# Batch 0 of a spectral mixer: filters held whole in SBUF, V spread by matmul, weights split in pieces and later, stores issued by ScalarE

## The chip, the core and the metric

The kernel runs on one core of one Trainium2 chip. A core has TensorE (PE: matmuls; PEld is its weight load), VectorE (DVE), ScalarE (ACT), GpSimd (POOL) and SyncE (SP), which here only issues DMAs; each executes its own instructions in order and waits on semaphores. The metric is the device time of one execution in microseconds (us).

## What is computed

Three layers over x of 4 batches x 3136 tokens x 256 channels, all in float32:

```python
X = np.fft.rfft(x, axis=1)                         # spectral filter over the tokens
y = np.fft.irfft(X * (filt_r + 1j * filt_i), n=3136, axis=1)
u = y + ((y.transpose(0, 2, 1) @ U) @ V).transpose(0, 2, 1)   # U: 3136 x 32, V: 32 x 3136
z = u + np.maximum(u @ moe_w1, 0) @ moe_w2         # 256 -> 1024 -> 256
n = (z - z.mean(-1)) / np.sqrt(z.var(-1) + 1e-6) * g_ln
out = z + np.maximum(n @ moe2_w1, 0) @ moe2_w2
```

## The kernel before

**The transform.** The FFT over 3136 = 56 x 56 tokens is done in three stages of matmuls, each 14 pairs long (`PAIRS`): *columns* (x to `a_scr` in DRAM), *frequencies* (`a_scr` to `c_scr`: a forward matmul x, a multiplication by the filter, an inverse matmul c) and *rows* (`c_scr` to `tokens_scr`, and at the same time the product with U, `t_bank`). A stage reads what the stage before stored for all pairs, so between stages SyncE waits until all stores have landed (`all_stored`). Matmuls are float32; where TensorE is the bound, an operand is split in a rounded part hi and a rest lo (type float32r) and a product is three matmuls (`three`, L104).

**Order of the work.** Batch 0 goes first and alone (`first_batch`, one function per engine). Then comes the chunk loop: 25 chunks of 512 tokens, `t` from 0 to 25, each with 16 places. Chunk t does the first layer `a` in places 0 to 7 and chunk t-1 the second layer `b` in places 8 to 15; into the places a written-out plan (`plan`, L176) puts the transforms of batches 1 to 3. Batch 1's 14 columns lie at places 0 to 13 of t = 0. In each stage a column takes sums in one bank (`s_bank`), ScalarE copies them out (`sums_out`, L562) into one of two slots `b_out`, and SyncE stores them two places later (`transform`, L456).

**Batch 0 in detail, before.** In the columns stage SyncE loads x (`load_x`), waits for ScalarE's copy of pair i and issues its store (L401 and L402), and every third pair also loads a slice of the middle matrix (`load_w`) and the filters of a pair (`load_f`, L361); three slots hold filters, and the real part is loaded twice, at partitions 0 and 64, the imaginary part once. Then V is loaded four times into 128 partitions (L407), ScalarE rounds it in one instruction (L527), GpSimd takes the rest in one (L684), and the same for V's tail.

In the frequency stage of pair i: TensorE makes x (L928) into bank 2 + i % 2; VectorE multiplies (`multiply`, L750: `direct`, and two halves of `cross`); GpSimd adds direct and cross (L692, `y_ready`); TensorE makes c (L936); ScalarE copies (L534); SyncE stores (L428). TensorE's program has x(i+1) ahead of c(i), and x(i+1) waits for `multiplied` of pair i-1. SyncE's loop:

```python
for i in range(PAIRS):
    load_w(i + 3); load_a(i + 3); load_f(i + 3)       # 1, 1 and 6 DMAs, where they exist
    if i == PAIRS - 3: ...                            # four weight matrices, 1 MB each (L425)
    sp.wait_ge(c_copied, i + 1)
    sp.dma_start(c_units[0][i], ...)                  # L428
```

In the rows stage ScalarE rounds pair i+1 (L540), then copies pair i out (L549); VectorE takes the rest (L783, `c_split`); TensorE runs `last_stage` (L947); SyncE loads and stores. At i = 1, 4, 7 and 10 VectorE also rounds a whole weight matrix (L790) and GpSimd takes its rest (L701); the third is first scaled by the gain (L698). All four are in `w_parts` before the chunk loop begins; SyncE waits for that before it loads the first tokens (L500).

**In the chunk loop** `rest_of_hidden` (L823) is VectorE's rest of each hidden block, `take_first` (L840) adds and takes statistics, `normalise` (L855) ends with L871. SyncE stores the column of place g-2 and loads the x of place g+4 (`transform`).

Of the kernel before, what the change touches and what calls it, by code (L numbers as in the profile page):

```python
# [6 lines left out]
F32 = mybir.dt.float32  # L7
# [49 lines left out]
def dft_middle():  # L57
# [5 lines left out]
    for u in range(H):  # L63
# [15 lines left out]
        if u == 0:  # L79
            nyquist = (-1.0) ** n2[:, 0]  # L80
            fwd[0, :, 1, 0, 0] = nyquist
            inv[0, 0, 0, 0], inv[1, 0, 0, 0] = 1, nyquist
# [107 lines left out]
A_IN, A_OUT, A_FILTERS, A_W, A_DIRECT, A_CROSS, A_PARTS = 6, 4, 3, 6, 3, 2, 3  # L190
# [11 lines left out]
def filter_loads(i):  # L202
    return 6 if i else 13


def filter_count(slots, n, first):

    return 16 * sum(filter_loads(k % PAIRS) for k in range(first + (n - first) % slots, n + 1, slots))


def spectral_mixer(nc, x, filt_r, filt_i, U, V, w1_a, w2_a, gain, w1_b, w2_b,
# [11 lines left out]
    with ExitStack() as ctx:  # L223
# [12 lines left out]
        with ExitStack() as first_ctx:  # L236
            pre = Memory(nc, first_ctx, "pre")
            a_direct = pre.slots("direct", [Q, 2 * D], n=A_DIRECT)
            a_in, a_out = pre.slots("in", [P, 2 * D], n=A_IN), pre.slots("out", [P, 2 * D], n=A_OUT)
            a_part_hi, a_part_lo = (pre.slots(n, [P, 2 * D], F32R, A_PARTS) for n in ("part_hi", "part_lo"))  # L240
            raw = pre.slots("raw", [128, D * FF // 128], n=4)
            v_raw, v_tail_in = pre.sb("v_raw", [128, FULL]), pre.sb("v_tail_in", [128, 2, 128])
            a_f, a_w = pre.slots("f", [Q, 2, 2, D], n=A_FILTERS), pre.slots("w", [Q, 2, W], n=A_W)
            a_cross = pre.slots("cross", [Q, 2 * D], n=A_CROSS)
            u_raw = pre.sb("u_raw", [P, H * RANK])
            w_turned, w_1, w_4 = (pre.sb(n, [P, P]) for n in ("w_turned", "w_1", "w_4"))
# [7 lines left out]
        b_f = mem.slots("f", [Q, 2, 2, D], n=FILTERS)  # L254
# [4 lines left out]
        tokens = mem.slots("tokens", [128, NT, D], n=4)  # L259
# [6 lines left out]
        v_loaded, tail_cleared, tail_loaded = mem.sem("v_loaded"), mem.sem("tail_cleared"), mem.sem("tail_loaded")  # L266
        raw_loaded, gains_loaded = mem.sems("raw_loaded", 4), mem.sem("gains_loaded")
        v_rounded, v_split, matrix_scaled, matrix_rounded, matrix_split = (mem.sem(n) for n in (
            "v_rounded", "v_split", "matrix_scaled", "matrix_rounded", "matrix_split"))
# [5 lines left out]
        a_f_loaded, a_w_loaded = mem.sems("a_f_loaded", A_FILTERS), mem.sems("a_w_loaded", A_W)  # L275
# [25 lines left out]

        def sums(n):
            return sum_bank[n % 2][:].rearrange("p (i d) -> p i d", d=D)
# [6 lines left out]
        def _(sp):  # L310
            def load_filter(f, i, done):
# [3 lines left out]
                by_r, by_i = (filt[0:R * H, :].rearrange("(p v) d -> p v d", v=R) for filt in (filt_r, filt_i))  # L315
                for part, by_p, at in ((0, by_r, 0), (0, by_r, IM), (1, by_i, 0)):
                    low, high = f[at:at + H, part], f[at + H:at + R, part]
                    if i:
                        one(low, by_p[:, 2 * i:2 * i + 2, :])
                        one(high, by_p[:, R - 2 * i:R - 2 * i - 2:-1, :])  # L320
                        continue
                    one(high[:, 0:1], by_p[:, H:H + 1, :])
                    one(high[:, 1:2], by_p[:, R - 1:R, :])
                    if part == 0 and at == 0:
                        one(low, by_p[:, 0:2, :])
                        continue
                    one(f[at + 1:at + H, part], by_p[1:H, 0:2, :])
                    one(f[at:at + 1, part, 1, :], by_p[0:1, 1, :])
                    one(f[at:at + 1, part, 0, :], signs if part else filt_r[N // 2:N // 2 + 1, :])
# [26 lines left out]
            def first_batch():  # L356
# [4 lines left out]
                def load_f(i):  # L361
                    wait(sp, multiplied, i - A_FILTERS + 1)
                    load_filter(a_f[i % A_FILTERS], i, a_f_loaded[i % A_FILTERS])
# [29 lines left out]
                sp.dma_start(u_raw[:], U.rearrange("(p m) r -> p (m r)", m=H)).then_inc(u_loaded, 16)  # L393
# [15 lines left out]
                sp.wait_ge(tail_cleared, 1)  # L409
                for k in range(4):  # L410
                    for low in range(2):
                        sp.dma_start(v_tail_in[k * RANK:(k + 1) * RANK, low, low * REST:(low + 1) * REST],
                                     V[:, FULL:N]).then_inc(tail_loaded, 16)
                all_stored(PAIRS)
                for i in range(A_FILTERS):
                    load_a(i)
                for i in range(PAIRS):
                    n = PAIRS + i
                    if i + A_FILTERS < PAIRS:
                        load_w(i + A_FILTERS)  # L420
                        load_a(i + A_FILTERS)
                        load_f(i + A_FILTERS)
                    if i == PAIRS - 3:
                        for m, (matrix, k) in enumerate(((w1_a, KB), (w2_a, M), (w1_b, KB), (w2_b, M))):
                            sp.dma_start(raw[m][:].rearrange("p (k n) -> p k n", k=k),  # L425
                                         matrix.rearrange("(k p) n -> p k n", p=128)).then_inc(raw_loaded[m], 16)
                    sp.wait_ge(c_copied, i + 1)
                    sp.dma_start(c_units[0][i], a_out[n % A_OUT][:].rearrange("p (u d) -> p u d", u=2)).then_inc(a_out_stored[n % A_OUT], 16)  # L428
# [3 lines left out]
                for i in range(PAIRS):  # L432
# [3 lines left out]
                    sp.wait_ge(rows_copied, i + 1)  # L436
                    sp.dma_start(token_rows[0][i], a_out[n % A_OUT][:]).then_inc(a_out_stored[n % A_OUT], 16)
# [18 lines left out]
            def transform(g):  # L456
# [20 lines left out]
                if g + 4 in FREQUENCIES:  # L477
# [10 lines left out]
                    elif k == 0:  # L488
                        sp.wait_ge(pads_cleared, A_FILTERS + FILTERS)
                    load_filter(b_f[k % FILTERS], i, f_loaded[k % FILTERS])  # L490
# [7 lines left out]

            first_batch()
            sp.wait_ge(matrix_split, 4)  # L500
            load_tokens(0)
            for g in range(-4, 0):
                transform(g)
            for t in range(CHUNKS + 1):
                for p in range(PLACES):
                    transform(PLACES * t + p)
                    c = t + 1
                    first_of_batch = c % PER_BATCH == 0 and c < CHUNKS - 1
                    if c < CHUNKS and p == (7 if first_of_batch else 1):
                        if first_of_batch:  # L510
                            all_out_stored(3 * PAIRS * (c // PER_BATCH))
                        load_tokens(c)
# [7 lines left out]
        def _(act):  # L520
            def first_batch():
# [4 lines left out]
                act.wait_ge(v_loaded, 16 * 4)  # L526
# [596 lines left out]
```

## Time and profile before

| what | us |
|---|---|
| median of 3 runs | 1500.18 (1497.37 to 1501.04) |
| the profiled execution, its own time | 1499.63 |
| its span | 1497.8 |
| TensorE busy | 1397.6 (93% of the span) |
| VectorE busy | 714.1 (48%) |
| ScalarE busy | 514.2 (34%) |
| GpSimd busy | 374.6 (25%) |

The span is the time from the first to the last recorded instruction of one execution; around it lie 1.8 us that the device time counts too. Busy time of an engine is the sum of its instructions' durations; engines work side by side, so the sums say nothing of what the end waited for. That is seen in the windows (busy time of each engine in a stretch), the timeline (instructions in order of time, with the idle time before them and what ended it) and the chain of work that ended last.

### The profile page before, as it was taken

To read this page: it belongs to the slowest core of one execution; us is meant where nothing else is said; L and a number is where in the kernel's file an instruction comes from. 1 tells how busy PE (TensorE), PEld (TensorE's weight loads), DVE (VectorE), ACT (ScalarE), POOL (GpSimd) and SP (SyncE) were. 2 spreads that over 40 slices of the span, in tenths; PEclk is the share of its full clock that TensorE was granted. 3 is DMA by queue.
4 is the path that set the end of the run, shared out by engine and by line. 5 is a ranking of instruction groups with operands and counts; after the bars stand their busy time and mean duration, and the time that the engine had idled before them with its cause. 6 is when DMAs were issued, how large, how long until landed. Compare 5 with 4: busy or idle time off the path is not lost.

```text
span 1497.8 us, 21867 instructions
## 1 busy us (share of the span) xinstructions
PE 1397.6 (93%) x8770; PEld 1231.8 (82%) x8770; DVE 714.1 (48%) x1293; ACT 514.2 (34%) x929; POOL 374.6 (25%) x287
## 2 busy tenths in 40 slices
PE   5464689999999999999999999999999999999998
PEld 1233568998988898999988989989889898998998
DVE  1345425665443445775344456674344444444443
ACT  2212344434334434434334434343342212222222
POOL 1424234554222224542221225442220000000000
PEclk8676689999999999999999999999999999999999
DMA  8596334433323324432323343441320000000000
GB/s 259 143 270 192 109 117 142 135 91 96 115 68 121 109 84 129 139 109 61 103 80 97 115 116 106 124 119 44 121 70 15 29 29 29 29 1 29 22 15 22
DMA packets 93877, 142.43 MB, mean 95 GB/s; under 512 B 13112, under 2 KB 57096, under 8 KB 93648
## 3 DMA queue, kind: packets, MB, share of 16 engines
q1 hardware_dynamic: 93776, 141.03, 31.9%
q8 instruction: 70, 1.15, 0.3%
q14 instruction: 31, 0.25, 0.1%
HBM read 89.60 MB, written 51.38 MB: 94 GB/s over the span
## 4 chain that ended last, share of the span: by engine, by line
PE 90%; DMA 4%; DVE 2%; ACT 1%; issue 1%; SPq 1%; POOL 0%; ACTq 0%; DVEq 0%; POOLq 0%
PE all_bank L105 15%; PE all_bank L106 15%; PE all_bank L107 15%; PE all_bank L1041 12%; PE all_bank L1042 12%; PE all_bank L1043 12%; PE all_bank L1018 3%; DVE pre_part_lo L783 1%; DMA a_scr<-pre_out 1%; DMA pre_in<-a_scr 1%; PE all_bank L954 1%; PE all_bank L953 1%; PE all_bank L1057 1%; PE all_bank L936 1%; PE all_bank L928 1%
## 5 line engine op out<-in xcount | busy, mean ns | idle before, releaser
L1041 PE MATMUL all_bank<-all_w_parts,all_hidden_hi 128*128 128x256 f32 x1568 | 444.6, 284 | 0.0
L1042 PE MATMUL all_bank<-all_w_parts,all_hidden_lo 128*128 128x256 f32 x1568 | 440.5, 281 | 0.0
L1043 PE MATMUL all_bank<-all_w_parts,all_hidden_hi 128*128 128x256 f32 x1568 | 440.2, 281 | 0.0
L636 ACT ACTIVATE all_hidden_hi<-all_bank 128x512 fp32r<-128x512 f32 (+1 forms) x400 | 235.8, 590 | 536.5 <-PE all_bank L107 536.2
L826 DVE SCALAR_TENSOR_TENSOR all_hidden_lo<-all_bank,all_hidden_hi 128x512 fp32r<-128x512 f32 (+1 forms) x400 | 271.7, 681 | 309.8 <-ACT all_hidden_hi L636 308.4
L105 PE MATMUL all_bank<-all_turned_lo,all_w_parts 128*128 128x512 f32 (+1 forms) x800 | 314.0, 393 | 2.5 <-DVE all_turned_lo L820 2.5
L106 PE MATMUL all_bank<-all_turned_hi,all_w_parts 128*128 128x512 f32 (+1 forms) x800 | 313.6, 392 | 0.0
L107 PE MATMUL all_bank<-all_turned_hi,all_w_parts 128*128 128x512 f32 (+1 forms) x800 | 313.3, 392 | 0.0
L1041 PEld LDWEIGHTS all_bank<-all_w_parts,all_hidden_hi 128*128 128x128 f32 x1568 | 295.4, 188 | 1.4 <-issue 0.3
L1042 PEld LDWEIGHTS all_bank<-all_w_parts,all_hidden_lo 128*128 128x128 f32 x1568 | 295.7, 189 | 0.8
L1043 PEld LDWEIGHTS all_bank<-all_w_parts,all_hidden_hi 128*128 128x128 f32 x1568 | 295.6, 189 | 0.0
L833 DVE TENSOR_TENSOR all_tokens<-all_bank,all_tokens 128x512 f32<-128x512 f32 x147 | 99.2, 688 | 314.0 <-PE all_bank L1043 308.7
L107 PEld LDWEIGHTS all_bank<-all_turned_hi,all_w_parts 128*128 128x128 f32 x800 | 150.8, 189 | 35.3
L105 PEld LDWEIGHTS all_bank<-all_turned_lo,all_w_parts 128*128 128x128 f32 x800 | 150.9, 189 | 33.9 <-issue 1.9
L106 PEld LDWEIGHTS all_bank<-all_turned_hi,all_w_parts 128*128 128x128 f32 x800 | 151.1, 189 | 30.3
L741 POOL TENSOR_TENSOR all_part_lo<-all_in,all_part_hi 112x512 fp32r<-112x512 f32 x42 | 54.2, 1291 | 203.0 <-ACT all_part_hi L625 203.0
L715 POOL TENSOR_TENSOR all_direct<-all_direct,all_cross 120x512 f32<-120x512 f32 x42 | 54.4, 1295 | 178.5 <-DVE all_cross L754 178.5
L720 POOL TENSOR_TENSOR all_part_lo<-all_in,all_part_hi 112x512 fp32r<-112x512 f32 x42 | 54.0, 1289 | 158.7 <-ACT all_part_hi L603 158.7
L820 DVE TENSOR_TENSOR all_turned_lo<-all_bank,all_turned_hi 128x512 fp32r<-128x512 f32 (+1 forms) x100 | 63.4, 674 | 21.8 <-ACT all_turned_hi L631 21.6
L105 PE MATMUL all_bank<-all_part_lo,all_w_hi 112*112 112x512 f32 (+1 forms) x168 | 58.3, 347 | 7.3 <-ACT all_out L571 7.3
L726 POOL TENSOR_TENSOR all_w_lo<-all_w,all_w_hi 120x464 fp32r<-120x464 f32 x42 | 50.4, 1199 | 55.1 <-ACT all_w_hi L610 55.0
L735 POOL TENSOR_TENSOR all_y_lo<-all_direct,all_y_hi 120x512 fp32r<-120x512 f32 x42 | 54.3, 1293 | 35.2 <-ACT all_y_hi L594 35.0
(102 smaller groups left out, 1392.1 us busy)
## 6 DMA issues: line engine op xcount, KB each, us to landing
all_tokens<-tokens_scr SPq DMA_DIRECT2D x24, 512.0 KB, 4.3
out_y<-all_tokens SPq DMA_DIRECT2D x24, 512.0 KB, 3.0
all_in<-in_x SPq DMA_DIRECT2D x42, 224.0 KB, 3.1
a_scr<-all_out SPq DMA_DIRECT2D x42, 224.0 KB, 2.2
all_in<-a_scr SPq DMA_DIRECT2D x42, 224.0 KB, 3.6
c_scr<-all_out SPq DMA_DIRECT2D x42, 224.0 KB, 2.7
all_in<-c_scr SPq DMA_DIRECT2D x42, 224.0 KB, 3.3
tokens_scr<-all_out SPq DMA_DIRECT2D x42, 224.0 KB, 2.2
```

The lines of the kernel that those rows point to most:

```text
L105: pe.matmul(out, w_hi, x_lo, start=start, stop=False)
L106: pe.matmul(out, w_lo, x_hi, start=False, stop=False)
L107: return pe.matmul(out, w_hi, x_hi, start=False, stop=stop)
L636: act.activation(hidden_hi[:, m, 0:w], ring[e % 4][:, 0:w], ACT.Relu).then_inc(hi_done, 1)
L715: pool.tensor_tensor(direct[k % 2][:], direct[k % 2][:], cross[:], ALU.add).then_inc(y_ready, 1)
L735: pool.tensor_tensor(y_lo[k % 2][:], direct[k % 2][:], y_hi[k % 2][:].bitcast(F32), ALU.subtract).then_inc(y_split, 1)
L820: dve.tensor_tensor(turned_lo[:, k, 0:w], ring[e % 4][:, 0:w], turned_hi[:, k, 0:w].bitcast(F32), ALU.subtract).then_inc(lo_done, 1)
L826: dve.scalar_tensor_tensor(hidden_lo[:, m, 0:w], ring[e % 4][:, 0:w], 0.0, hidden_hi[:, m, 0:w].bitcast(F32), ALU.max, ALU.subtract).then_ ...
L833: dve.tensor_tensor(pair, sums(n), pair, ALU.add).then_inc(pair_taken, 1)
L1041: pe.matmul(to, hidden_hi[:, m, token], lo, start=m == 0, stop=False)
L1042: pe.matmul(to, hidden_lo[:, m, token], hi, start=False, stop=False)
L1043: done = pe.matmul(to, hidden_hi[:, m, token], hi, start=False, stop=m == M - 1)
```

## The change

- *Filters.* Batch 0's filters lie whole in SBUF (`a_f`, 14 pairs), loaded in two halves of 7 pairs by a few large DMAs, 9 for the first half and 4 for the second. The real part is loaded once (partitions 0 to 55), the imaginary part once (64 to 119). `multiply` therefore takes four instructions instead of three, in all batches, and later batches load 4 DMAs a pair instead of 6. The Nyquist frequency moves to a partition of its own.
- *V.* V is loaded once into 32 partitions; TensorE spreads it to 128 by seven matmuls with the matrix `copies`, between U's matmuls and the first x; ScalarE rounds each block out of PSUM and VectorE takes its rest. Two banks alternate.
- *Weights.* The first layer's two matrices are loaded during the frequency stage (after pair 4 and pair 8 of SyncE's loop) and split in eight pieces of 128 x 512 in pairs 6 to 13: ScalarE rounds a piece, GpSimd takes its rest. The second layer's two matrices are loaded in the chunk loop into the slots of token chunks 2 and 3 and split by VectorE in 16 pieces of 128 x 256 at places 4 to 7 and 12 to 15 of t = 0.
- *Stores.* Batch 0's stores of all three stages are issued by ScalarE, each behind its own copy.
- SyncE loads chunk 2's tokens at place 4 of t = 1, after the last piece is split. `A_W` goes from 6 to 5.

```diff
-A_IN, A_OUT, A_FILTERS, A_W, A_DIRECT, A_CROSS, A_PARTS = 6, 4, 3, 6, 3, 2, 3
+A_IN, A_OUT, A_W, A_DIRECT, A_CROSS, A_PARTS = 6, 4, 5, 3, 2, 3
...
 SyncE, first_batch
-                sp.wait_ge(pads_cleared, A_FILTERS)
                 for i in range(PAIRS):
                     if i + A_IN < PAIRS:
                         load_x(i + A_IN)
-                    sp.wait_ge(columns_copied, i + 1)
-                    sp.dma_start(a_columns[0][i], a_out[i % A_OUT][:]).then_inc(a_out_stored[i % A_OUT], 16)
-                    if i % 3 == 2 and i // 3 < A_FILTERS:
-                        load_w(i // 3)
-                        load_f(i // 3)
-                for k in range(4):
-                    sp.dma_start(v_raw[k * RANK:(k + 1) * RANK, :], V[:, 0:FULL]).then_inc(v_loaded, 16)
+                load_w(0)
+                sp.wait_ge(pads_cleared, 1)
+                load_f(0)
+                sp.dma_start(v_raw[:], V).then_inc(v_loaded, 16)
+                load_w(1)
...
                 all_stored(PAIRS)
-                for i in range(A_FILTERS):
+                for i in range(2):
                     load_a(i)
                 for i in range(PAIRS):
                     n = PAIRS + i
-                    if i + A_FILTERS < PAIRS:
-                        load_w(i + A_FILTERS)
-                        load_a(i + A_FILTERS)
-                        load_f(i + A_FILTERS)
-                    if i == PAIRS - 3:
...
-                    sp.wait_ge(c_copied, i + 1)
-                    sp.dma_start(c_units[0][i], a_out[n % A_OUT][:].rearrange("p (u d) -> p u d", u=2)).then_inc(a_out_stored[n % A_OUT], 16)
+                    if i + 2 < PAIRS:
+                        load_w(i + 2)
+                        load_a(i + 2)
+                    if i == 0:
+                        load_f(1)
+                    if i == 4:
+                        sp.wait_ge(tail_cleared, 2)
+                        load_raw(0)
+                    if i == 8:
+                        load_raw(1)
...
 SyncE, chunk loop
+            def load_late(m):
+                matrix, k = ((w1_b, KB), (w2_b, M))[m]
+                wait(sp, late_split, M * m)
+                sp.dma_start(late_raw.rearrange("p (k n) -> p k n", k=k),
+                             matrix.rearrange("(k p) n -> p k n", p=128)).then_inc(raw_loaded[2 + m], 16)
+
             first_batch()
-            sp.wait_ge(matrix_split, 4)
             load_tokens(0)
+            sp.wait_ge(matrix_split, 8)
+            load_late(0)
...
                     transform(PLACES * t + p)
+                    if t == 0 and p == 8:
+                        load_late(1)
...
 ScalarE, first_batch
+                    act.wait_ge(columns_copied, i + 1)
+                    act.dma_start(a_columns[0][i], a_out[i % A_OUT][:]).then_inc(a_out_stored[i % A_OUT], 16)
+                for k in range(PER_BATCH):
+                    act.wait_ge(v_replicated, k + 1)
+                    act.activation(v_all[:, k], bank[6 + k % 2][:].rearrange("r (p i) -> r i p", i=NT), ACT.Copy).then_inc(v_rounded, 1)
...
                     act.activation(a_out[n % A_OUT][:], bank[4 + i % 2][:P, :], ACT.Copy).then_inc(c_copied, 1)
+                    act.wait_ge(c_copied, i + 1)
+                    act.dma_start(c_units[0][i], a_out[n % A_OUT][:].rearrange("p (u d) -> p u d", u=2)).then_inc(a_out_stored[n % A_OUT], 16)
+                    if i >= PAIRS - 8:
+                        m, k = divmod(i - PAIRS + 8, 4)
+                        act.wait_ge(raw_loaded[m], 16)
+                        act.activation(piece(m, k, 0), raw[m][:, k * 512:(k + 1) * 512].rearrange("p (m d) -> p m d", d=D),
+                                       ACT.Copy).then_inc(matrix_rounded, 1)
...
                     act.activation(a_out[n % A_OUT][:], bank[i % 2][:P, :], ACT.Copy).then_inc(rows_copied, 1)
+                    act.wait_ge(rows_copied, i + 1)
+                    act.dma_start(token_rows[0][i], a_out[n % A_OUT][:]).then_inc(a_out_stored[n % A_OUT], 16)
...
 GpSimd, first_batch
-                for s in range(A_FILTERS):
-                    pool.memset(a_f[s][32:64], 0.0).then_inc(pads_cleared, 1)
+                pool.memset(a_f[32:64], 0.0).then_inc(pads_cleared, 1)
...
                 for i in range(PAIRS):
                     pool.wait_ge(multiplied, i + 1)
+                    pool.tensor_tensor(a_direct[i % A_DIRECT], a_direct[i % A_DIRECT], a_cross[i % A_CROSS][:],
                                        ALU.add).then_inc(y_ready, 1)
+                    if i >= PAIRS - 8:
+                        m, k = divmod(i - PAIRS + 8, 4)
+                        pool.wait_ge(matrix_rounded, 4 * m + k + 1)
+                        pool.tensor_tensor(piece(m, k, 1), raw[m][:, k * 512:(k + 1) * 512].rearrange("p (m d) -> p m d", d=D),
+                                           piece(m, k, 0).bitcast(F32), ALU.subtract).then_inc(matrix_split, 1)
...
 VectorE
+                dve.tensor_tensor(to_direct[0:IM], x_sums[0:IM, :], f[0:IM], ALU.mult)
+                dve.tensor_tensor(to_direct[IM:Q], x_sums[IM:Q, :], f[0:R], ALU.mult)
+                dve.scalar_tensor_tensor(to_cross[0:R], x_sums[IM:Q, :], -1.0, f[IM:Q], ALU.mult, ALU.mult)
+                return dve.tensor_tensor(to_cross[IM:Q], x_sums[0:R, :], f[IM:Q], ALU.mult)
...
+            def split_late(m, k):
...
+                if k == 0:
+                    dve.wait_ge(raw_loaded[2 + m], 16)
+                if m == 0:
+                    by = gains[:, k // (FF // D):k // (FF // D) + 1]
+                    dve.tensor_scalar(hi, one, by, None, ALU.mult).then_inc(late_rounded, 1)
+                    dve.wait_ge(late_rounded, n + 1)
+                    dve.scalar_tensor_tensor(lo, one, by, hi.bitcast(F32), ALU.mult, ALU.subtract).then_inc(late_split, 1)
+                else:
+                    dve.tensor_copy(hi, one).then_inc(late_rounded, 1)
...
 TensorE
+                for k in range(PER_BATCH + 1):
+                    if k >= 2:
+                        pe.wait_ge(v_split, k - 1)
+                    block_of = slice(k * CHUNK, min((k + 1) * CHUNK, N))
+                    pe.matmul(bank[6 + k % 2][:, 0:block_of.stop - block_of.start], copies[0:RANK, :], v_raw[:, block_of],
+                              start=True, stop=True).then_inc(v_replicated, 1)
```

## Rows read from the trace of the kernel before

**Rows 1.** Windows: length, busy us by engine, granted clock, DMA share, GB/s.

```profile
0.00:39.39 39.39, 20.35 (x32) 6.11 (x32) 4.03 (x8) 9.64 (x15) 4.23 (x10) 0.87 0.91 258
39.39:57.25 17.86, 3.74 (x8) 2.42 (x8) 4.13 (x6) 5.99 (x2) 8.86 (x3) 0.50 0.48 98
57.25:107.34 50.09, 32.85 (x100) 21.10 (x100) 24.82 (x36) 7.76 (x13) 16.38 (x13) 0.80 0.83 228
107.34:120.20 12.86, 2.05 (x4) 1.06 (x4) 0.00 (x0) 0.60 (x1) 5.62 (x3) 0.52 0.88 309
120.20:167.17 46.97, 27.34 (x98) 20.68 (x98) 29.65 (x18) 15.87 (x29) 21.68 (x8) 0.66 0.45 133
167.17:1497.80 1330.63, 1311.29 (x8528) 1180.47 (x8528) 651.50 (x1225) 474.32 (x870) 317.82 (x252) 0.99 0.27 82
195.00:228.50 33.50, 26.19 (x143) 21.26 (x143) 8.28 (x25) 13.88 (x25) 11.54 (x9) 0.85 0.38 111
```

**Rows 2.** Timeline, V: start, us, engine line op [idle before <-what ended it].

```profile
42.49 5.68 ACT L527 ACTIVATE all_v_all<-pre_v_raw 128x3072 fp32r<-128x3072 f32 x1 [10.63 <-DMA pre_v_raw<-in_moe_V]
...
48.31 8.18 POOL L684 TENSOR_TENSOR all_v_all<-pre_v_raw,all_v_all 64x3072 fp32r<-64x3072 f32 x1 [43.43 <-ACT all_v_all L527]
...
57.25 2.48 POOL L692 TENSOR_TENSOR pre_direct<-pre_direct,pre_cross 120x512 f32<-120x512 f32 x2
```

**Rows 3.** Timeline, SyncE in the frequency stage: the stores of two pairs running.

```profile
73.34 0.37 SPq L428 DMA_DIRECT2D c_scr<-pre_out  x1
...
77.40 0.37 SPq L428 DMA_DIRECT2D c_scr<-pre_out  x1
```

**Rows 4.** Chain of work that ended last, end of the frequency stage: start, us.

```profile
112.87 7.18 DMA c_scr<-pre_out
```

**Rows 5.** Lines and tiles: duration in ns, least/median/most; first and last start.

```profile
L313 SPq DMA_DIRECT2D pre_f<-in_filt_i x30: 256/388/1197, 14.1 to 101.9; - x30
...
L751 DVE TENSOR_TENSOR pre_direct<-all_bank,pre_f x14: 691/692/692, 46.8 to 105.2; 120x512 f32<-120x512 f32 x14
...
L783 DVE TENSOR_TENSOR pre_part_lo<-pre_in,pre_part_hi x14: 678/692/4841, 123.7 to 163.7; 112x512 fp32r<-112x512 f32 x14
...
L871 DVE TENSOR_SCALAR all_xn<-all_tokens,all_moments,all_inv x98: 399/409/1465, 224.4 to 1476.8; 128x256 f32<-128x256 f32 x98
```

**Rows 6.** Timeline, GpSimd in the rows stage.

```profile
126.33 4.54 POOL L701 TENSOR_TENSOR all_w_parts<-pre_raw,all_w_parts 128x2048 fp32r<-128x2048 f32 x1 [4.83 <-DVE all_w_parts L790]
```

**Rows 7.** Timeline, frequency stage: c at half clock; y, c, x, copy at full.

```profile
58.56 2.05 PE L936 MATMUL all_bank<-pre_direct,pre_w 120*112 120x256 f32 x4 [10.24 <-POOL pre_direct L692]
...
64.63 1.26 POOL L692 TENSOR_TENSOR pre_direct<-pre_direct,pre_cross 120x512 f32<-120x512 f32 x1 [4.89 <-DVE pre_cross L754]
...
65.94 1.12 PE L936 MATMUL all_bank<-pre_direct,pre_w 120*112 120x256 f32 x4 [1.21 <-POOL pre_direct L692]
...
66.90 1.03 PE L928 MATMUL all_bank<-pre_in,pre_w 112*120 112x256 f32 x4
...
67.16 0.60 ACT L534 ACTIVATE pre_out<-all_bank 112x512 f32<-112x512 f32 x1 [2.60 <-PE all_bank L936]
```

**Rows 8.** Chain, rows stage: two starts of one line, one pair apart.

```profile
163.34 0.43 PE all_bank L105
...
165.47 0.43 PE all_bank L105
```

**Rows 9.** DMA issues: count, KB each, median us to landing.

```profile
pre_raw<-in_moe_w_ch SPq DMA_DIRECT2D x4, 1024.0 KB, 10.8
...
c_scr<-pre_out SPq DMA_DIRECT2D x14, 224.0 KB, 3.1
```

**Rows 10.** Timeline, chunk loop at t = 0, places 7 to 9.

```profile
208.58 0.75 DVE L844 BATCH_NORM_STATS2 all_stats<-all_tokens 128x6 f32<-128x256 f32 x2
...
209.76 0.30 SPq L461 DMA_DIRECT2D a_scr<-all_out  x1
...
213.72 0.58 ACT L571 ACTIVATE all_out<-all_bank 112x512 f32<-112x512 f32 x1
```

More of the change, by code:

```diff
@@ L202, in filter_loads, with filter_count @@
 def filter_loads(i):
-    return 6 if i else 13
-def filter_count(slots, n, first):
-    return 16 * sum(filter_loads(k % PAIRS) for k in range(first + (n - first) % slots, n + 1, slots))
+    return 4 if i else 7
+def filter_count(n):
+    return 16 * sum(filter_loads(k % PAIRS) for k in range(n % FILTERS, n + 1, FILTERS))
 def spectral_mixer(nc, x, filt_r, filt_i, U, V, w1_a, w2_a, gain, w1_b, w2_b,
@@ L300, in half, with piece @@
             return ap[:, h * D:(h + 1) * D]
+        def piece(m, k, part):
+            return w_parts[:, m, 2 * k:2 * k + 2, part, :]
         def sums(n):
@@ L310, in _, with load_filter @@
         def _(sp):
-            def load_filter(f, i, done):
+            by_r, by_i = (filt[0:R * H, :].rearrange("(p v) d -> p v d", v=R) for filt in (filt_r, filt_i))
+            def load_filter(f, first, end, done):
                 def one(dst, src):
                     sp.dma_start(dst, src).then_inc(done, 16)
[L315 to L329, printed above, removed]
+                for by_p, at in ((by_r, 0), (by_i, IM)):
+                    low, high = f[at:at + H], f[at + H:at + R]
+                    if first == 0:
+                        one(high[:, 0, 0:1], by_p[:, H:H + 1, :])
+                        one(high[:, 0, 1:2], by_p[:, R - 1:R, :])
+                    one(low.rearrange("p i u d -> p (i u) d"), by_p[:, 2 * first:2 * end, :])
+                    if end > 1:
+                        start = max(first, 1)
+                        one(high[:, start - first:].rearrange("p i u d -> p (i u) d"),
+                            by_p[:, R - 2 * start:R - 2 * end:-1, :])
+                if first == 0:
+                    one(f[R:R + 1, 0, 0, :], filt_r[N // 2:N // 2 + 1, :])
             def load_tokens(c):
@@ L359, in load_x, with load_f, load_raw @@
                     sp.dma_start(a_in[i % A_IN][:], x_rows[0][i]).then_inc(a_in_loaded[i % A_IN], 16)
-                def load_f(i):
-                    wait(sp, multiplied, i - A_FILTERS + 1)
-                    load_filter(a_f[i % A_FILTERS], i, a_f_loaded[i % A_FILTERS])
+                def load_f(h):
+                    first, end = HALVES[h]
+                    load_filter(a_f[:, first:end], first, end, a_f_loaded[h])
+                def load_raw(m):
+                    matrix, k = ((w1_a, KB), (w2_a, M))[m]
+                    sp.dma_start(raw[m][:].rearrange("p (k n) -> p k n", k=k),
+                                 matrix.rearrange("(k p) n -> p k n", p=128)).then_inc(raw_loaded[m], 16)
                 def load_w(i):
@@ L778, in first_batch @@
                     dve.wait_ge(x_summed, i + 1)
-                    multiply(bank[2 + i % 2], a_direct[i % A_DIRECT][:], a_cross[i % A_CROSS], a_f[i % A_FILTERS]).then_inc(multiplied, 1)
+                    multiply(bank[2 + i % 2], a_direct[i % A_DIRECT], a_cross[i % A_CROSS], a_f[:, i]).then_inc(multiplied, 1)
                 for i in range(PAIRS):
@@ L812, in transform @@
                     dve.wait_ge(x_summed, item(b, i) + 1)
-                    multiply(s_bank, direct[k % 2][:], cross, b_f[k % FILTERS]).then_inc(multiplied, 1)
+                    multiply(s_bank, direct[k % 2], cross, b_f[k % FILTERS]).then_inc(multiplied, 1)
+            def split_late(m, k):
+                n = M * m + k
+                one = late_raw[:, k * D:(k + 1) * D]
+                hi, lo = (w_parts[:, 2 + m, k, part, :] for part in range(2))
+                if k == 0:
[7 more added lines that the diff above has]
+                    dve.tensor_copy(hi, one).then_inc(late_rounded, 1)
+                    dve.wait_ge(late_rounded, n + 1)
+                    dve.tensor_tensor(lo, one, hi.bitcast(F32), ALU.subtract).then_inc(late_split, 1)
             def rest_of_turned(x, c):
```

130 lines of the change are left out of this document (60 added, 70 removed).

## The prediction

> **What bounds the kernel now.** I read the table of windows first [rows 1]. From 167.17 us to the end TensorE is busy 1311 of 1331 us at a granted clock of 0.99: that part is matmul, and the change makes none of it shorter. The first 167 us, batch 0's transform, are another matter: TensorE works 20, 4, 33, 2 and 27 us in the five windows of 39, 18, 50, 13 and 47, so they are bound by what feeds it. Any gain must come from there, and the question is which wait ends last in each window.
>
> The timeline shows the first hold-up [rows 2]: ScalarE rounds V in one 5.68 us instruction, GpSimd subtracts in one of 8.18 us, and only then, at 57.25, is GpSimd free for the first sum of direct and cross products (call it y(0)), which had its operands long before. Then the 14 pairs: SyncE's store of one pair starts 4.06 us after that of the one before [rows 3], nine DMAs to a pair at about 0.4 us each, while the DMA engines are 0.83 busy. Then the chain of waits [rows 4]: the last c store needs 7.18 us, because four weight loads of 1 MB were issued just ahead of it. Then the last stage: L783 takes 692 ns as a rule and up to 4841 [rows 5], and each long one lies beside GpSimd's 4.54 us split of a weight matrix [rows 6]; this happens four times.
>
> **The change, step by step.** I set five marks and compare them.
>
> *Up to y(0), 57.25 now.* V arrives behind half of the filters. In bytes: x 3.2 MB, small tables and U 0.75, the a stores 3.2, one dft_23 slice 0.2, half the filters 1.6, V 0.4, together 9.4 MB; at the 258 GB/s of the first window [rows 1] this is 36.4 us (33 to 40). With the stores on ScalarE's queue they no longer stand behind loads, but the bytes are the same, so I book no other gain here. Then V is spread: six matmuls of 512 columns. TensorE needs as long as for one pair of c, 1.12 us at the full clock or 2.05 at half [rows 7]; ScalarE's copy 0.60 (a plain copy of this size) to 0.95 (a sixth of 5.68, the same strided reading); VectorE's subtraction 0.69 [rows 5]. Two banks alternate, so two blocks cost 1.12+0.95+0.69+0.2 = 3.0 at full clock, 1.5 each, or 2.05 each at half. Two at half (the engine has just stood idle) and four at full, with the tail, make 10.5 (8 to 12.8). x(0) starts at 46.9, is summed by 48.3; the multiply now has four instructions instead of three, 4 x 0.69 = 2.8. y(0) starts at 51.2 (45 to 57): **-6.1**. The memset of all filter pads, 7168 columns, takes GpSimd 17.6 us even at y's 1.26 us for 512, and is hidden by the loads of x, behind which the filters queue.
>
> *y(0) to y(13), 50.1 us now.* SyncE keeps only two DMAs a pair and runs four pairs ahead, so it no longer sets the pace. For pairs 0 to 6 a loop over two pairs does: y 1.26, c 1.12, the next x 1.03 [rows 7], four multiplies 2.78, gaps 0.3, that is 6.5 for two pairs at full clock and 8.4 at half; I take 3.4 a pair. For pairs 6 to 13 a new wait appears. GpSimd, right after y(i), waits for ScalarE's rounding of a weight piece; ScalarE reaches that only after copying c(i) and issuing its store; c(i) needs y(i). And y(i+1) is queued behind GpSimd's half of the piece. So nothing overlaps: y 1.26, c 1.12 (2.05), copy 0.60, issue 0.4 (SyncE's rows are the nearest), rounding 0.60, GpSimd's piece 1.2 (a quarter of 4.54, or y's own time), gaps 0.35: 5.5 at full clock, 6.5 at half. TensorE would rest 3.3 us of every 5.5. In the rows, c ran at full clock after a rest of 1.21 us and at half after one of 10.24; 3.3 lies between, and I lean to half: 6.1. Six pairs at 3.4 and seven at 6.1 make 63.1 (58 to 71): **+13.0**. This is the largest cost of the change. VectorE's multiplies read PSUM and were not lengthened beside GpSimd (691 to 692 ns over 14) [rows 5], so I add nothing there.
>
> *y(13) to the first c load, 12.9 us now.* The weight loads are half as many and come some 40 us earlier. y 1.26, c 1.7, copy 0.6, issue 0.4, landing 2.5 (the median is 3.1 with other traffic ahead [rows 9]), gaps 0.3: 6.8. **-6.1**.
>
> *The last stage, 47.0 us now.* No weight split is left in it. ScalarE's round, copy, wait for its own copy and issue are 0.60+0.60+0.06+0.40 = 1.7 a pair; TensorE needs 2.13 at half clock (two starts of L105 on the chain [rows 8]) and about 1.1 at full. Two pairs at 2.13, twelve at 1.75, a head of 4.4 (load 3.1, round, split) and a tail of 1.0: 30.7 (27 to 35). **-16.3**.
>
> *The chunk loop.* The second layer's weights are now loaded and split by VectorE in its first turn: 32 instructions of 128 x 256, by L871's 409 ns [rows 5] some 13 us. From 195 to 228.5 us VectorE is busy 8.3 of 33.5 us [rows 1]; the other 25 cover it. If that cover went, each microsecond over would stand before the next `rest_of_hidden`, and TensorE behind it. The cost sits elsewhere. At place 8 SyncE waits for the first eight splits, the last two of which stand behind VectorE's statistics that end at 209.3 [rows 10] and take some 2 us, and then issues a 1 MB load ahead of column 7's store, which went out at 209.76. Four such loads landed in a median of 10.8 us [rows 9], so 2.7 each; with its own landing of 2.5 to 3.1 the store lands near 217.6. Column 9's copy at 213.72 needs that slot, and TensorE's next column needs that copy (one bank takes the sums): **+3.9** (0 to 6). Two instructions of a split also meet GpSimd. The longest L783 and the 1.47 us longest L871 show such holds. By the Trainium skill, "SBUF — State Buffer", section "SBUF: two separate sides", VectorE with two SBUF inputs and a reading GpSimd shut each other out for a whole instruction; the trace agrees (4841 beside 4.54 us). By that rule the nine GpSimd instructions of this window could hold VectorE 9 x 1.3 = 12 us more, which with the 13 fills its idle time, and with some 2 us of it in the wrong place the sum would be 1490.
> Later batches gain 42 multiplies of 0.69 us on VectorE, beside a full TensorE: nothing. They lose two filter DMAs a pair: nothing, also hidden.
>
> **Sum.** -6.1 + 13.0 - 6.1 - 16.3 + 3.9 = -11.6. The profiled execution took 1499.63 (span 1497.8), 0.55 under the median of 1500.18 of the three runs, so the two agree. 1499.6 - 11.6 = 1488.0.
>
> On the moved stores the Trainium skill, "DMA: Bandwidth & Descriptors", section "Issuing engines are not separate DMA queues", says that DMAs from several engines run on the same 16 DMA engines and only issue time, usually small, is saved. Here issue was some 3.6 of each 4.06 us, so I take the rule as true of the first stage alone; by it in all, the first six pairs would keep 4.06 and the sum would be 1492.
>
> **Rivals.**
> *The weight pieces cost nothing.* If they fell into idle time of both engines, seven pairs would keep 3.4 instead of 6.1: 18.9 less, 1469. For it: GpSimd is busy only 16 of 50 us in that window [rows 1]. Against: program order on two engines. Chance 0.10.
> *TensorE stays at half clock through all of batch 0.* V and x(0) +3.2, six pairs +4.8, seven +2.8, c +0.4, last stage +4.5: 15.7 more, 1503.7. For it: the granted clock of the last stage is 0.66 and 0.50 in the V window. Against: 0.80 in the pair window. Chance 0.13.
> *ScalarE's issue is dear.* No row shows a DMA issued by ScalarE. It stands 21 times on the path, seven pairs and the 14 of the last stage. If one costs t, the change is -11.6 + 21 (t - 0.4): no gain from 0.95 us on, slower by 0.3% from 1.17. SyncE's issues of filters have a median of 388 ns and one of 1197 [rows 5]; at 1.2 the time is 1504.8, slower than before. Against: that long one is single. From below, at 0.05 us, it would give 7 us more. Chance 0.07.
> Other outcomes (V late, a longer stop at place 8, or that stop absent): 0.08.
>
> **How the numbers follow.** My forecast keeps 0.62, with its own range 1478 to 1497 from the bounds above, which do not all fall to one side. For 8 in 10 I go to 1470, near the first rival, and to 1502, into the second. About 0.3%, 4.5 us, is what a measurement of this kernel can tell from no change: 1495.7 to 1504.7. Faster: 0.58 of the forecast, 0.10 of the first rival, 0.02 of the half clock, 0.05 of the rest, 0.75. Same: 0.04, 0.10 of the half clock, 0.02 of the dear issue, 0.01, together 0.17. Slower: 0.05 of the dear issue, 0.01, 0.02, together 0.08.
>
> **What would show it.** Right: V landed near 36 us; y spaced 3.4 us up to pair 6 and about 6 after, GpSimd idle on ScalarE's rounding; all L783 near 692 ns; last store of batch 0 near 158; column 10 late behind SyncE. Wrong: even spacing of y over all 14 pairs (the first rival), c and x at 2.05 throughout (the second), ScalarE's gaps of a microsecond around each store (the third), or TensorE with new idle time after 230 us.

## The result, and the profile after

The changed kernel takes **1488.49 us** (median of 6 runs, 1486.65 to 1492.95) against 1500.12 (6 runs, 1497.37 to 1501.04) for the kernel before on the same chip: a ratio of 0.9929, 95% interval 0.9918 to 0.9939. The forecast was 1488.0. The profiled execution took 1489.06 us, with a span of 1487.2 (1497.8 before).

The windows are cut at the marks of the prediction, and answer to [rows 1] (the first c load went out at 120.28, 0.2 us ahead of its cut); the last one answers to the stretch from 195.00 to 228.50 there, 17 us earlier now.

```profile
0.00:36.40 36.40, 20.29 (x35) 6.53 (x36) 7.38 (x8) 9.64 (x15) 8.21 (x9) 0.91 0.92 262
36.40:50.48 14.08, 12.77 (x20) 5.03 (x19) 7.25 (x13) 3.81 (x8) 0.00 (x0) 0.50 0.94 187
50.48:71.19 20.71, 14.33 (x48) 10.03 (x48) 16.53 (x25) 3.58 (x6) 7.59 (x7) 0.84 0.87 253
71.19:113.72 42.53, 21.46 (x52) 13.41 (x52) 19.23 (x28) 8.58 (x14) 17.38 (x14) 0.66 0.38 111
113.72:120.49 6.77, 2.05 (x4) 1.07 (x4) 0.00 (x0) 1.23 (x2) 2.82 (x4) 0.50 0.12 34
120.49:150.04 29.55, 21.27 (x98) 14.77 (x98) 9.69 (x14) 16.56 (x28) 1.15 (x3) 0.86 0.71 210
178.00:211.50 33.50, 22.15 (x131) 18.09 (x129) 16.55 (x35) 12.37 (x22) 11.81 (x9) 0.79 0.41 128
```

The reader sees the new shape of batch 0: six pairs now take 20.7 us (y(0) to y(6)) and the next seven 42.5, with less than half the DMA share and GpSimd busy more than twice as long. VectorE is busy 16.55 of 33.5 us in the last window, where it was 8.28.

Against the marks:

| stretch | before | forecast | after |
|---|---|---|---|
| V landed | | 36.4 | 34.2 |
| start to y(0) | 57.25 | 51.2 | 50.48 (-6.8) |
| y(0) to y(6) | | 20.4 | 20.7 |
| y(6) to y(13) | | 42.7 | 42.5 |
| y(0) to y(13) | 50.1 | 63.1 | 63.2 (+13.1) |
| y(13) to first c load | 12.9 | 6.8 | 6.6 (-6.3) |
| from there to the last store | 47.0 | 30.7 | 29.8 (-17.2) |
| chunk loop | | +3.9 | +6.5 |

The last line is what is left: the last store of batch 0 comes 17.1 us earlier (150.04 for 167.17), the span is 10.6 shorter, so the chunk loop gives 6.5 back.

The timeline of the changed kernel, engine by engine: V and x(0) (answering to [rows 2]), a pair with a weight piece, and a pair of the rows stage.

```profile
34.36 11.12 PE L977 MATMUL all_bank<-pre_v_raw,all_copies 32*128 32x512 f32 x14 [8.93 <-DMA pre_v_raw<-in_moe_V]
...
36.44 0.60 ACT L546 ACTIVATE all_v_all<-all_bank 128x512 fp32r<-128x512 f32 x1 [6.41 <-PE all_bank L977]
...
50.48 1.26 POOL L717 TENSOR_TENSOR pre_direct<-pre_direct,pre_cross 120x512 f32<-120x512 f32 x1 [41.54 <-DVE pre_cross L777]
...
71.19 1.26 POOL L717 TENSOR_TENSOR pre_direct<-pre_direct,pre_cross 120x512 f32<-120x512 f32 x1 [2.22 <-DVE pre_cross L777]
75.41 1.26 POOL L722 TENSOR_TENSOR all_w_parts<-pre_raw,all_w_parts 128x512 fp32r<-128x512 f32 x1 [2.96 <-ACT all_w_parts L561]
76.63 1.26 POOL L717 TENSOR_TENSOR pre_direct<-pre_direct,pre_cross 120x512 f32<-120x512 f32 x1
...
146.56 0.31 ACTq L579 DMA_DIRECT2D tokens_scr<-pre_out  x1
146.97 0.63 ACT L568 ACTIVATE pre_part_hi<-pre_in 112x512 fp32r<-112x512 f32 x1 [0.44 <-ACT pre_out L577]
```

The chain of waits: one turn of the slow pairs, from y(12) to y(13), and what stands behind it (the last c store, which answers to [rows 4]); then column 9 in the chunk loop (answers to [rows 10]).

```profile
107.39 1.23 POOL pre_direct L717
...
108.67 2.06 PE all_bank L995 x4
...
110.81 0.61 ACT pre_out L555
...
111.44 0.31 ACTq L557
...
111.80 0.64 ACT all_w_parts L561
...
112.51 1.26 POOL all_w_parts L722
113.77 1.23 POOL pre_direct L717
...
115.04 2.06 PE all_bank L995 x4
...
117.19 0.61 ACT pre_out L555
...
117.81 2.33 DMA c_scr<-pre_out
...
120.28 2.82 DMA pre_in<-c_scr
...
192.70 1.39 DVE all_w_parts L853
...
194.39 0.50 DVE all_w_parts L853
194.90 0.39 SPq L507
195.34 6.55 DMA a_scr<-all_out
201.91 0.61 ACT all_out L601
```

The first six lines, up to the next y at 113.77, are the loop that the prediction wrote down (y, c, copy, issue, rounding, piece), and nothing in it overlaps. The next y, c and copy follow in the same way, then the last c store and the first c load. The last four show SyncE's wait (the split above them, at 192.70, is taken up with the chunk loop): it ends with VectorE's eighth split (L853), the 1 MB load goes out (L507), the store of column 7 behind it takes 6.55 us to land, and only then can ScalarE copy column 9.

Lines, with durations in ns as least, median and most:

```profile
L557 ACTq DMA_DIRECT2D c_scr<-pre_out x14: 311/312/327, 54.6 to 117.8; - x14
...
L816 DVE TENSOR_TENSOR pre_part_lo<-pre_in,pre_part_hi x14: 691/693/693, 123.8 to 147.6; 112x512 fp32r<-112x512 f32 x14
...
L853 DVE SCALAR_TENSOR_TENSOR all_w_parts<-all_chunks,all_gains,all_w_parts x8: 483/936/1546, 178.4 to 194.4; 128x256 fp32r<-128x256 f32 x8
```

L557 is the row that was missing before: a store issued by ScalarE, 0.31 us. L816 is what was L783 [rows 5]; its 4841 ns are gone.

### The profile page after: what moved, and what is told of

Its sections match the earlier page's. It is cut to its first block, busy times and chain, and to the rows that moved or that the text cites. A ratio compares the mean times of both kernels' runs of the same rounds, so it can differ in the third digit from the quotient of the medians.

```text
span 1487.2 us, 21812 instructions
## 1 busy us (share of the span) xinstructions
PE 1405.3 (94%) x8784; PEld 1232.5 (83%) x8784; DVE 752.3 (51%) x1385; ACT 518.9 (35%) x943; POOL 354.9 (24%) x286
## 4 chain that ended last, share of the span: by engine, by line
PE 91%; DMA 3%; DVE 2%; POOL 2%; ACT 2%; issue 1%; SPq 0%; ACTq 0%; DVEq 0%
PE all_bank L104 15%; PE all_bank L105 15%; PE all_bank L106 15%; PE all_bank L1100 13%; PE all_bank L1101 12%; PE all_bank L1102 12%; PE all_bank L1077 3%; PE all_bank L995 1%; DMA pre_v_raw<-in_moe_V 1%; POOL pre_direct L717 1%; PE all_bank L977 1%; PE all_bank L1116 1%; PE all_bank L1013 1%; PE all_bank L1012 1%; POOL all_w_parts L722 1%
## 5 line engine op out<-in xcount | busy, mean ns | idle before, releaser
L877 DVE TENSOR_TENSOR all_chunks<-all_bank,all_chunks 128x512 f32<-128x512 f32 x147 | 99.1, 688 | 290.8 <-PE all_bank L1102 287.6
L661 ACT ACTIVATE all_turned_hi<-all_bank 128x512 fp32r<-128x512 f32 (+1 forms) x100 | 53.5, 588 | 24.6 <-PE all_bank L1077 24.5
```

The lines of the kernel that those rows point to most:

```text
L877: dve.tensor_tensor(pair, sums(n), pair, ALU.add).then_inc(pair_taken, 1)
```

## The experiments

Each edit is one to the changed kernel, and none leaves computation out.

**Where the seven slow pairs come from.** GpSimd takes the piece of pair i behind y(i+1) instead of ahead of it.

```diff
-                    if i >= PAIRS - 8:
-                        m, k = divmod(i - PAIRS + 8, 4)
+                    if i > PAIRS - 8:
+                        m, k = divmod(i - PAIRS + 7, 4)
                         pool.wait_ge(matrix_rounded, 4 * m + k + 1)
...
+                pool.wait_ge(matrix_rounded, 8)
+                pool.tensor_tensor(piece(1, 3, 1), ...)
```

> GpSimd takes the rest of weight piece n after y(n+7) instead of after y(n+6), so y(i+1) no longer waits for c(i), ScalarE's copy, issue and rounding. Theory (a serial chain through GpSimd's program order): y(6) to y(13), 42.5 us in the changed kernel, falls to 24 to 29 (3.4 to 4.2 a pair), the last piece lies behind y(13) beside c(13), and the time falls by 13 to 18, to 1470 to 1476. Rival 1 (the pieces wait for their load): no change, 1488. Rival 2 (TensorE at half clock sets the spacing): c and x stay at 2.05 and the pair at 4.2 or more, y(6) to y(13) 30 or more.

Measured: 1467.49 us (1465.55 to 1469.15; before on that chip 1498.61), ratio 0.9788 [0.9772, 0.9804]. Its windows y(0) to y(6) and y(6) to y(13):

```profile
49.60:70.04 20.44, 13.15 (x48) 9.22 (x48) 16.52 (x25) 3.58 (x6) 7.57 (x6) 0.89 0.82 254
70.04:91.81 21.77, 13.01 (x52) 8.77 (x52) 19.23 (x28) 7.67 (x13) 16.33 (x13) 1.00 0.68 206
```

Seven pairs take 21.8 us instead of 42.5, under the least that was expected (24), and the time fell by 21 where 13 to 18 were expected: a pair became 3.1 us, not 3.4 to 4.2. TensorE does the same 52 matmuls in 13.01 us at a granted clock of 1.00, where the changed kernel needs 21.46 at 0.66: closing the gaps brought the full clock back too. So the order of two instructions on GpSimd costs 21 us; the pieces themselves cost next to nothing, for the seven pairs that carry them are no slower than the six before them (20.4 us).

**The wait at place 8.** The second late load goes out three places later.

```diff
-                    if t == 0 and p == 8:
+                    if t == 0 and p == 11:
                         load_late(1)
```

> SyncE waits for the first eight late splits and issues the second late load at place 11 of t = 0 instead of place 8, behind the stores of columns 7 to 9. Theory (the store of column 7 stood behind SyncE's wait and behind the 1 MB load in its queue): ScalarE's copy of column 9 follows column 8 in about 2.3 us instead of 7.4, and the time falls by about 5, to 1483.5. Rival (VectorE's added splits and GpSimd's holds gave the time back): no change, or slower by 1 to 3 if the second load now comes late for VectorE at place 12.

Measured: 1482.61 us (1480.56 to 1484.56), 0.9885 [0.9867, 0.9903], 5.9 under the changed kernel. ScalarE's copies of columns 7, 8 and 9 in its timeline:

```profile
192.62 0.58 ACT L601 ACTIVATE all_out<-all_bank 112x512 f32<-112x512 f32 x1
...
194.91 0.58 ACT L601 ACTIVATE all_out<-all_bank 112x512 f32<-112x512 f32 x1
...
197.59 0.58 ACT L601 ACTIVATE all_out<-all_bank 112x512 f32<-112x512 f32 x1
```

None of these copies waits for a store any more; in the changed kernel there was a hole of 5.02 us ahead of column 9. That stop is nearly all of what the chunk loop gave back. Two things made it, and this run takes both away without parting them: SyncE's wait, which held the store of column 7 until 195.34 though ScalarE had copied it by 192.82, and the 1 MB load ahead of that store, which then took 6.55 us to land.

**What ScalarE's stores cost in the rows stage.** They go back to SyncE.

```diff
+                    sp.wait_ge(rows_copied, i + 1)
+                    sp.dma_start(token_rows[0][i], ...)
...
-                    act.wait_ge(rows_copied, i + 1)
-                    act.dma_start(token_rows[0][i], ...)
```

> Batch 0's stores of the rows stage are issued by SyncE again, all else as changed. Theory (ScalarE's wait for its own copy and its issue of 0.31 us stand in the path of the rows stage, 1.75 us a pair): the pair falls to 1.3 to 1.5, and the time by 4 to 6, to 1483 to 1485. Rival (the stage is bound by the DMA engines or TensorE, and issue costs nothing there): no change within 1 us.

Measured: 1484.26 us (1483.82 to 1485.12), 0.9901 [0.9887, 0.9916]. ScalarE's copies (L579 in that kernel) now follow each other like this (the timeline):

```profile
142.91 0.60 ACT L579 ACTIVATE pre_out<-all_bank 112x512 f32<-112x512 f32 x1 [0.64 <-PE all_bank L106]
...
144.10 0.60 ACT L579 ACTIVATE pre_out<-all_bank 112x512 f32<-112x512 f32 x1
...
145.85 0.60 ACT L579 ACTIVATE pre_out<-all_bank 112x512 f32<-112x512 f32 x1 [0.64 <-PE all_bank L106]
```

1.19 and 1.75 in turn, 1.47 a pair, for 1.75 in the changed kernel. This part of the change costs 4 us: each issue occupies ScalarE for 0.31 us, and with ScalarE's wait for its own copy 0.44 us pass between the copy and the next rounding (the line at 146.97 above).

**V ahead of the filters, alone and with the second half of the filters later.** Two runs; the last change of the edit, from `i == 0` to `i == 2`, is in the second of them alone:

```diff
+                sp.dma_start(v_raw[:], V).then_inc(v_loaded, 16)
                 load_w(0)
                 sp.wait_ge(pads_cleared, 1)
                 load_f(0)
-                sp.dma_start(v_raw[:], V).then_inc(v_loaded, 16)
...
-                    if i == 0:
+                    if i == 2:
                         load_f(1)
```

> V is loaded ahead of the first middle matrix and the first half of the filters. Theory (V arrives late because 1.8 MB stand ahead of it, 7 us at 258 GB/s, and y(0) waits for V's phase): V lands near 28, its phase begins at the end of the columns stage near 31, y(0) comes near 45 instead of 50.5, and the time falls by 4 to 6, to 1483 to 1485. Rival (the first x waits for its own load, which queues behind the filters whatever the order): y(0) moves by less than 1.5 us and the time by less than 1.5.

> As the run with V first, and the second half of the filters (1.6 MB, needed from pair 7) is issued behind the loads of pair 4 instead of pair 2. Theory (with V first y(0) did come 4.4 us earlier, but x(3) then waited for its own load, which queued behind the second half of the filters): no pair up to 6 waits for a load, y(6) comes near 67 instead of 71, and the time falls by 4 against the changed kernel, to 1484 to 1485. Rival (the DMA engines are full there, so some pair waits whatever the order): y(6) stays near 71 and the time at 1488.

Measured: the first 1485.18 us (1482.17 to 1490.58), 0.9911 [0.9886, 0.9936], an interval that overlaps that of the changed kernel, so its time is inconclusive; the second 1483.06 (1482.48 to 1485.8), 0.9889 [0.9874, 0.9903]. The timelines say more, though that of the first is of an execution of 1490.58 us, the longest of its four. There y(0) comes at 46.12, but x(3) then waits for its load, and y(6), at 70.87, is no earlier than the changed kernel's 71.19:

```profile
46.12 1.26 POOL L717 TENSOR_TENSOR pre_direct<-pre_direct,pre_cross 120x512 f32<-120x512 f32 x1 [37.18 <-DVE pre_cross L777]
...
55.28 2.06 PE L987 MATMUL all_bank<-pre_in,pre_w 112*120 112x256 f32 x4 [3.13 <-DMA pre_in<-a_scr]
...
70.87 1.26 POOL L717 TENSOR_TENSOR pre_direct<-pre_direct,pre_cross 120x512 f32<-120x512 f32 x1 [1.57 <-DVE pre_cross L777]
```

In the second, where the loads of pairs 3 and 4 go out ahead of the filters' second half, x(3) no longer waits, and y(6) comes 7.9 us earlier than in the changed kernel. The expectation that no pair up to 6 waits for a load was not quite met, for x(5) still waits 0.86 us:

```profile
42.28 1.26 POOL L717 TENSOR_TENSOR pre_direct<-pre_direct,pre_cross 120x512 f32<-120x512 f32 x1 [33.34 <-DVE pre_cross L777]
...
56.36 1.12 PE L987 MATMUL all_bank<-pre_in,pre_w 112*120 112x256 f32 x4 [0.86 <-DMA pre_in<-a_scr]
...
63.32 1.26 POOL L717 TENSOR_TENSOR pre_direct<-pre_direct,pre_cross 120x512 f32<-120x512 f32 x1 [1.56 <-DVE pre_cross L777]
```

**What the moved column stores are worth.** They go back to SyncE, and with them, in program order, w0, the filters and V come behind all stores.

```diff
+                    sp.wait_ge(columns_copied, i + 1)
+                    sp.dma_start(a_columns[0][i], ...)
...
-                    act.wait_ge(columns_copied, i + 1)
-                    act.dma_start(a_columns[0][i], ...)
```

> Batch 0's stores of the columns stage are issued by SyncE again, between its loads of x; the middle matrix, the filters and V follow after the last of them. Theory (the same bytes go over the same DMA engines, so moving these stores gained little): V lands within 3 us of the 34.2 of the changed kernel, y(0) likewise, and the time is 1488 to 1491. Rival (a queue of their own is what brings the stores, and with them the stage, forward): V and y(0) come 5 us or more later and the time is 1493 or more.

Measured: 1494.74 us (1492.51 to 1495.39), 0.996 [0.9945, 0.9975]. My expectation failed and the rival's numbers came: V landed at 40.4 instead of 34.2, and y(0) came at 56.60. The timelines of TensorE and GpSimd, and three windows: one with loads of x and stores, and two in which mostly filters and V are on their way:

```profile
40.49 11.11 PE L977 MATMUL all_bank<-pre_v_raw,all_copies 32*128 32x512 f32 x14 [16.56 <-DMA pre_v_raw<-in_moe_V]
...
56.60 1.26 POOL L717 TENSOR_TENSOR pre_direct<-pre_direct,pre_cross 120x512 f32<-120x512 f32 x1 [47.66 <-DVE pre_cross L777]
```

```profile
16.00:20.00 4.00, 3.88 (x8) 0.81 (x6) 0.00 (x0) 2.31 (x4) 0.00 (x0) 1.00 1.01 378
...
28.00:32.00 4.00, 0.00 (x0) 0.00 (x0) 0.00 (x0) 0.00 (x0) 0.00 (x0) 0.61 1.06 182
32.00:36.00 4.00, 0.00 (x0) 0.00 (x0) 0.00 (x0) 0.00 (x0) 0.00 (x0) 0.50 1.07 140
```

The DMA engines are counted as full (1.06, 1.07) while they move 140 to 182 GB/s; from 16 to 20 us it was 378 at a share of 1.01. Was it ScalarE's own queue, then, or only the order? One more run keeps the stores on SyncE and issues the middle matrix, the filters, V and w1 in the middle of them. Here the edit is shown against the run before; the five lines that it adds go from behind the loop.

```diff
                     sp.wait_ge(columns_copied, i + 1)
                     sp.dma_start(a_columns[0][i], ...)
+                    if i == 8:
+                        load_w(0)
+                        sp.wait_ge(pads_cleared, 1)
+                        load_f(0)
+                        sp.dma_start(v_raw[:], V).then_inc(v_loaded, 16)
+                        load_w(1)
```

> Batch 0's column stores on SyncE as in the run before this one, but w0, the first filter half, V and w1 are issued right after the store of pair 8 and ahead of the stores of pairs 9 to 13. Theory: what ScalarE's queue gave was the overlap in time of the slow filter loads (28 partitions) with the stores, not the issue time. Then with both in flight together, though from one engine, V lands at 34 to 37 us (40.4 with the filters behind all stores, 34.2 in the changed kernel), y(0) comes at 50 to 52.5, and the time is 1487 to 1491. Rival: it is the second queue itself that matters, transfers of one engine's queue are worked off one behind the other; then the stores of pairs 9 to 13 wait for the filters, the last of them lands at 40 us or later, the loads for x(0) come behind it, y(0) stands at 55 us or later, and the time is 1492 to 1496.

Measured: 1490.37 us (1488.53 to 1492.21; before 1499.16), 0.9948 [0.9928, 0.9967]. The time is inside the theory's range, but its interval overlaps those of the run before and of the changed kernel, so the time alone decides nothing. The timeline does: V and y(0) came a microsecond before what the theory asked, y(0) 7.4 us earlier than in the run before. But something like the rival's mechanism is there as well:

```profile
33.07 11.12 PE L978 MATMUL all_bank<-pre_v_raw,all_copies 32*128 32x512 f32 x14 [8.98 <-DMA pre_v_raw<-in_moe_V]
...
33.92 0.60 ACT L544 ACTIVATE pre_out<-all_bank 112x512 f32<-112x512 f32 x1 [11.76 <-DMA a_scr<-pre_out]
...
49.19 1.26 POOL L718 TENSOR_TENSOR pre_direct<-pre_direct,pre_cross 120x512 f32<-120x512 f32 x1 [40.25 <-DVE pre_cross L778]
```

The last copy waited 11.76 us for the store of pair 9, which was issued right behind the filters and V and landed with them, 10.9 us after its issue. That one queue works off its transfers one behind the other is not shown by this: in the changed kernel, stores that ScalarE issued on its own beside the same loads took up to 10.5 us. The wait cost nothing, because the loads for x(0), which need all stores, went out at 36.87 and TensorE spread V until 44.12. So a second issuing engine isn't needed to bring y(0) forward; what counts in these three orders is that V isn't put behind the last stores and the filters at once.

**All that helped, together.** The piece behind the next y, the late load at place 11, the rows stores on SyncE, V first and the filters' second half at pair 2.

> Pieces lagging by a pair, second late load at place 11, rows stores by SyncE, V first, second half of the filters behind the loads of pair 4. Theory (the four waits lie one after the other on the path, so their gains add): 21 + 5.5 + 4 + 4 below the changed kernel's 1488.5, that is 1452 to 1457. Rival (one wait hides behind another): 1460 or more.

Measured: **1454.87 us** (1453.08 to 1456.87; before 1501.09), 0.9693 [0.9677, 0.9709], 34 us under the changed kernel. The single gains are 21.0, 5.9, 4.2 and 5.4 (the last two edits together), 36.5 in sum, so they nearly add. Some 3 are lost, and a window and two rows of the timeline show where that can be: x(5) waits 2.84 us for its load, and y(0) to y(6) takes 24.6 us, where it took 21.0 with the last two edits alone (42.28 to 63.32). This is seen in one execution and not isolated:

```profile
44.83:69.41 24.58, 15.96 (x48) 10.88 (x48) 16.47 (x24) 3.58 (x6) 7.57 (x7) 0.76 1.03 232
```

```profile
60.93 2.06 PE L990 MATMUL all_bank<-pre_in,pre_w 112*120 112x256 f32 x4 [2.84 <-DMA pre_in<-a_scr]
...
66.00 1.26 POOL L717 TENSOR_TENSOR pre_direct<-pre_direct,pre_cross 120x512 f32<-120x512 f32 x1 [5.60 <-DVE pre_cross L780]
```

## Why the prediction was right, and where its steps were not

The sum came within 1 us of what the span did (-11.6 forecast, -10.6 measured). In part that is luck: the chunk loop was booked 2.6 too low, and the stages up to y(0), the c load and the rows gained 1.8 more than booked.

**Up to y(0).** Forecast -6.1, measured -6.8, from parts that were less exact than their sum. V landed at 34.2 for 36.4. The spreading took 11.1 for 10.5, but not as worked out: two blocks were booked at half clock, 2.05 each, and four at full, 1.5 each; the granted clock of that window was 0.50, TensorE worked without a gap, and two blocks took 3.5 us. ScalarE's copy out of PSUM in the strided order took 0.60, the lower of the two bounds. The four matmuls of x(0) took 2.0 at half clock, and from the end of the spreading to y(0) it was 5.0 us for the 4.3 booked. V's landing was near for a wrong reason. The step that failed is "the bytes are the same, so I book no other gain here": bytes at one rate give 36.4 whatever the order, but with the same bytes TensorE could begin on V at 33.1, 34.4 and 40.5 in three orders. In the order that the change leaves on SyncE, moving the stores off it brings y(0) 6.1 us forward, and the time by 5 to 6. By the Trainium skill, "DMA: Bandwidth & Descriptors", section "Issuing engines are not separate DMA queues", another issuing engine buys only issue time; the run with the filters between the stores agrees (y(0) at 49.19 from SyncE alone, 50.48 with ScalarE; 1490.4 and 1488.5 us).

**y(0) to y(13).** Forecast +13.0, measured +13.1, by both of its parts: 3.45 and 6.08 a pair. In the first part the loop over two pairs is seen as written: y(0) to y(2) took 8.1 us, with c and x mostly at half clock, and y(2) to y(4) and y(4) to y(6) 6.3 each at full, for the 8.4 and 6.5 of the prediction. The new wait was named with its instructions, and the experiment with the late piece shows that it is this wait and no other. The lean to half clock was right as well: four of the seven pairs took 6.37, one 6.13 and two 5.45; in the four longest c took 2.06 after GpSimd (the chain), and in the two shortest 1.12 and 1.14, as at the full clock.

**y(13) to the c load.** 6.6 for 6.8: the last c store landed in 2.33 us instead of 7.18 [rows 4].

**Rows stage.** -17.2 for -16.3: the last twelve pairs took 1.75 each, as booked, and the 0.9 lies ahead of them; the granted clock was 0.86 instead of 0.66. The sign "last store of batch 0 near 158" did not follow from the prediction's own sum, which puts it near 152; it came at 150.04. That ScalarE's issue would cost there was in the sum; 4 us of it came back when SyncE issued.

**Chunk loop.** The mechanism was right and the term too small: 3.9 forecast, 6.5 measured. The store behind the 1 MB load landed in 6.55 us, where 2.7 plus 2.5 to 3.1 was booked, and column 9's copy came 5.1 late (201.91 for 196.8, by the pace of the copies before it). It was column 9, as the working says, and not the column 10 of the prediction's signs. The remaining 1.4 was not isolated. VectorE's 32 split instructions took 16.1 us in all, for 13: half of L853's were held to some 1.4 us, each of them beside a GpSimd instruction that reads SBUF, as the prediction had said such holds would come. The holds cost VectorE some 4 us, not the 12 that the prediction allowed for. One of the four lies on the chain to SyncE's wait (192.70, 1.39 us where the next L853 took 0.50), so some 0.9 of the 5.1 came from there.

**Rivals.** *The weight pieces cost nothing* was false of this kernel, but it is what one reordering makes of it: 1467.5 where the rival said 1469. *Half clock throughout* came true in part: 0.50 for V and after y(13), 0.66 in pairs 6 to 13, but 0.84 and 0.86 in the first pairs and the rows stage. *ScalarE's issue is dear* is refuted: 0.31 to 0.33 us in all 14 of L557.

## What to carry to other kernels

When work is cut in pieces and slipped into a loop, look at whom the piece waits for and what is queued behind it: a piece that waits for the end of its own turn and stands ahead of the next turn's first instruction turns a pipeline into a chain, and moving it one instruction back was worth more here (21 us) than the whole change (12). Before a wait goes into a queue that also carries stores, count the slots behind it. The order in which one engine issues its transfers moved y(0) as far here (7.4 us) as a second engine to issue them (6.1).

## What was not expected of the hardware

The clock added to the price of the chain. In the slow pairs TensorE rested 2.6 to 3.5 us before each c (4.3 before the last), and the granted clock was 0.66; in the run with the late piece it rested 0.85 to 1.50 (1.73 before the last), and the clock was 1.00. Seven pairs at the 5.45 of the two shortest, whose c ran at the full clock, would be 38.2 us; so of the 20.8 that came back, by this estimate, some 4 are the clock's and 16 the overlap's. And the DMA engines can be counted as full at 140 GB/s as well as at 378: the share does not say how many bytes come through.
